# Padded loads, an earlier first sigmoid and a fourth row slot in an attention and two feed-forward kernel

### Which function is being tuned?

```python
for t in range(S):                      # q, k, v, f_logit: (4, 8, 768, 48)
    state = f[:, :, t, :, None] * state + np.einsum('bhd,bhe->bhde', k[:, :, t], v[:, :, t])   # f = sigmoid(f_logit)
    y[:, :, t] = np.einsum('bhd,bhde->bhe', q[:, :, t], state)
x = y.transpose(0, 2, 1, 3).reshape(3072, 384)
h = x @ w_in                            # 384 x 2048
x = (h * tanh(softplus(h))) @ w_out     # 2048 x 384
x = (sigmoid(x @ w_gate) * (x @ w_val)) @ w_out2   # 384 x 1536 twice, 1536 x 384
```

### What does the change do?

The host lays q, k and the gate logits out with the pads in place (0, 0 and 30), so each load is one transfer of 128 partitions in place of two of 48, and the memsets of these tiles go; those of `qt` and `wide` move to GpSimd. A one-column sigmoid runs first on ScalarE. At the hand-over the second layer's first sigmoid, product and split are done ahead of the copies of the last sums, and TensorE waits for those copies tile by tile, at the projections that overwrite the banks. The output gets a fourth row slot and a store semaphore for each slot; the very last tile's middle copy is done by VectorE. No other buffer is moved.

```diff
-ZEROED = 15
+SLOT = [[0, 1, 2], [3, 0, 1]]
+USES = [[(t, c) for t in range(TP) for c in range(KC) if SLOT[t][c] == slot] for slot in range(KC + 1)]
+ZEROED = 11
...
+        at = [top_of_glo]
+        row_spare = sb("row_spare", [P, TILE], F32, at)
+        assert at[0] <= nc.sbuf_usable_end, at
+        rows = [[rows_out[:, 0], rows_out[:, 1], rows_out[:, 2]], [row_spare[:, :], rows_out[:, 0], rows_out[:, 1]]]
...
+            def rows_of(src):
+                return src.rearrange("h r a t -> (h r) a t")
 
             def load_x(g, n):
-                load_pairs(xb[:, n % 2], f[g], x_in[n % 2])
+                sp.dma_start(xb[:, n % 2], rows_of(f[g])).then_inc(x_in[n % 2], 16)
 
             def load_k(g, n):
-                load_pairs(kb[:, n % 3], k[g], k_in[n % 3])
+                sp.dma_start(kb[:, n % 3], rows_of(k[g])).then_inc(k_in[n % 3], 16)
 
             def load_q(g, n):
-                load_pairs(qb[:, n % NCH], q[g], q_in[n % NCH])
+                sp.dma_start(qb[:, n % NCH], rows_of(q[g])).then_inc(q_in[n % NCH], 16)
...
-            for load, set_, count in ((load_x, zeroed, 1), (load_k, zeroed, 2), (load_q, pads_done, 1)):
-                sp.wait_ge(set_, count)
-                for n in range(2):
+            for n in range(2):
+                for load in (load_x, load_k, load_q):
                     load(n, n)
-            load_v(0, 0)
+                if n == 0:
+                    load_v(0, 0)
...
             def store(p, t):
                 for c in range(KC):
 
-                    sp.wait_ge(o_done, (p * TP + t) * KC + c + 1)
+                    if isinstance(p, int) and t == TP - 1 and c == 1:
+                        sp.wait_ge(last_done, 1)
+                    else:
+                        sp.wait_ge(o_done, (p * TP + t) * KC + (c if isinstance(p, int) and t == TP - 1 and c > 1 else c + 1))
                     sp.dma_start(out[c * P:(c + 1) * P, bass.ds(p * PASS + t * TILE, TILE)],
-                                 rows_out[:, c, :]).then_inc(stored, 16)
-
-            with sp.Fori(0, NPASS) as p:
+                                 rows[t][c]).then_inc(stored[SLOT[t][c]], 16)
+
+            with sp.Fori(0, NPASS - 1) as p:
                 for t in range(TP):
                     store(p, t)
-            sp.wait_ge(stored, 16 * NPASS * TP * KC + 16)
+            for t in range(TP):
+                store(NPASS - 1, t)
+            for slot in range(KC + 1):
+                sp.wait_ge(stored[slot], 16 * NPASS * len(USES[slot]) + 16)
...
-            pool.memset(qb[:, :, :, :], 0.0).then_inc(pads_done, 1)
             pool.memset(ident[:, :], 0.0).then_inc(const_done, 1)
             pool.memset(causal[:, :], 1.0).then_inc(const_done, 1)
-
-            pool.memset(consts[:, 8:9], 0.0).then_inc(stored, 16)
+            pool.memset(qt[:, :, :, :], 0.0).then_inc(pads_done, 1)
+            pool.memset(wide[:, :, :], 0.0).then_inc(pads_done, 1)
+
+            for slot in range(KC + 1):
+                pool.memset(consts[:, 3 + 4 * slot:4 + 4 * slot], 0.0).then_inc(stored[slot], 16)
...
+            act.wait_ge(zeroed, 1)
+            act.activation(consts[:, 14:15], consts[:, 13:14], ACT.Sigmoid)
             act.wait_ge(zeroed, ZEROED)
+            act.wait_ge(pads_done, 2)
             run_a(act, 5, 4, attention)
...
             def mish(p, i):
+                if isinstance(p, int) and (p, i) == (NPASS, 1):
+                    act.wait_ge(g_ready, NPASS * N1)
+                    sigmoid(0, 0)
+                    product_high(0, 0)
...
-                act.wait_ge(stored, (p * TP + t) * (16 * KC) + 16)
                 for c in range(KC):
-                    act.activation(rows_out[:, c], acc[t * KC + c][:, :], ACT.Copy).then_inc(o_done, 1)
+                    if isinstance(p, int) and (p, t, c) == (NPASS - 1, TP - 1, 1):
+                        continue
+                    uses = USES[SLOT[t][c]]
+                    act.wait_ge(stored[SLOT[t][c]], (p * len(uses) + uses.index((t, c))) * 16 + 16)
+                    act.activation(rows[t][c], acc[t * KC + c][:, :], ACT.Copy).then_inc(o_done, 1)
 
             def glu(p, i):
                 if (at := back(p, i, 2, N2, NPASS)) and at[1] >= N2 - TP:
                     sums_out(*at)
+                if isinstance(p, int) and (p, i) == (0, 0):
+                    return
...
-            dve.memset(xb[:, :, :, :], 30.0).then_inc(zeroed, 1)
-            dve.memset(kb[:, :, :, :], 0.0).then_inc(zeroed, 1)
-
+            dve.memset(consts[:, 13:14], 0.0).then_inc(zeroed, 1)
             dve.memset(gate[:, :], 0.0).then_inc(zeroed, 1)
-            for t in (first, last, wide, qt[:, :, 0, :], qt[:, :, 1, :]):
+            for t in (first, last):
                 dve.memset(t[:, :, :], 0.0).then_inc(zeroed, 1)
             dve.memset(halves, 0.0).then_inc(zeroed, 1)
             dve.memset(consts[:, 0:1], 0.5).then_inc(zeroed, 1)
@@ -604,7 +624,6 @@
             dve.memset(halves[HALF:P, 1:2], 1.0).then_inc(zeroed, 1)
             dve.memset(last[:, :, C:C + 1], 1.0).then_inc(zeroed, 1)
             dve.wait_ge(zeroed, ZEROED)
-            dve.wait_ge(pads_done, 1)
...
-                dve.memset(xb[:, 0], 30.0).then_inc(padded_again, 1)
-                dve.memset(kb[:, 0], 0.0).then_inc(padded_again, 1)
                 dve.memset(kv, 0.0).then_inc(kv_done, 1)
-                dve.wait_ge(padded_again, 2)
...
-            run(dve, NPASS, N2, 0, 0, product)
+            def mish(p, i):
+                for lag, do in ((0, silu), (1, low), (0, cubic), (0, finish)):
+                    if at := lag_b(p, i, lag):
+                        do(*at)
+                if isinstance(p, int) and (p, i) == (NPASS, 1):
+                    product(0, 0)
+                if (at := lag_b(p, i, LOOK + 1)) and at[1] >= N1 - TP:
+                    sums_low(*at)
+
+            run(dve, NPASS, POS1, LOOK + 1, LOOK + 1, mish, 2)
+
+
+            run(dve, NPASS, N2, 1, 0, product, 1)
+
+            uses = USES[SLOT[TP - 1][1]]
+            dve.wait_ge(acc2_done, NPASS * N2)
+            dve.wait_ge(stored[SLOT[TP - 1][1]], ((NPASS - 1) * len(uses) + uses.index((TP - 1, 1))) * 16 + 16)
+            dve.tensor_copy(rows[TP - 1][1], acc[(TP - 1) * KC + 1][:, :]).then_inc(last_done, 1)
...
+                if isinstance(p, int) and (p, j) == (0, 0):
+                    pe.wait_ge(x2lo_done, ((NPASS - 1) * TP + t + 1) * KC)
...
-                if isinstance(p, int) and (p, i) == (0, 1):
-                    pe.wait_ge(x2lo_done, NPASS * TP * KC)
...
-    def by_chunk(x):
+    def by_chunk(x, pad):
 
         x = x.reshape(B, PAIRS, 2, NCH, C, D)
-        return np.ascontiguousarray(x.transpose(0, 3, 2, 5, 1, 4)).reshape(B * NCH, 2, D, PAIRS, C)
+        rows = np.full((B * NCH, 2, HALF, PAIRS, C), pad, np.float32)
+        rows[:, :, :D] = x.transpose(0, 3, 2, 5, 1, 4).reshape(B * NCH, 2, D, PAIRS, C)
+        return rows
```

More of the change, by code:

```diff
@@ L196, in attention_mlp_mlp @@
         scan_done, carried, zq_done, sums_done = sem("scan_done"), sem("carried"), sem("zq_done"), sem("sums_done")
-        padded_again = sem("padded_again")
         redo_y, redo_yt, redo_hi = sem("redo_y"), sem("redo_yt"), sem("redo_hi")
@@ L208, in attention_mlp_mlp @@
         gate_done, val_done, sig_done, p_done = sem("gate_done"), sem("val_done"), sem("sig_done"), sem("p_done")
-        phi_done, p_ready, acc2_done, o_done, stored = sem("phi_done"), sem("p_ready"), sem("acc2_done"), sem("o_done"), sem("stored")
+        phi_done, p_ready, acc2_done, o_done, stored = sem("phi_done"), sem("p_ready"), sem("acc2_done"), sem("o_done"), [sem(f"stored{i}") for i in range(KC + 1)]
+        last_done = sem("last_done")
         N1 = J1 * TP
@@ L261, in unit1 @@
                 load_w(unit, (in_unit(w_in, unit // 2), out_unit(w_out1, unit // 2))[unit % 2])
-            def load_pairs(tile, src, in_):
-                for par in range(2):
-                    sp.dma_start(tile[par * HALF:par * HALF + D], src[par]).then_inc(in_, 16)
+            def rows_of(src):
+                return src.rearrange("h r a t -> (h r) a t")
             def load_x(g, n):
-                load_pairs(xb[:, n % 2], f[g], x_in[n % 2])
+                sp.dma_start(xb[:, n % 2], rows_of(f[g])).then_inc(x_in[n % 2], 16)
             def load_k(g, n):
-                load_pairs(kb[:, n % 3], k[g], k_in[n % 3])
+                sp.dma_start(kb[:, n % 3], rows_of(k[g])).then_inc(k_in[n % 3], 16)
             def load_q(g, n):
-                load_pairs(qb[:, n % NCH], q[g], q_in[n % NCH])
+                sp.dma_start(qb[:, n % NCH], rows_of(q[g])).then_inc(q_in[n % NCH], 16)
             def load_v(g, n):
@@ L323, in redo_loads @@
                     sp.wait_ge(redo_free, g + 1)
[L324 to L328, removed]
+                    for tile, src in ((xb, f), (kb, k), (qb, q)):
+                        sp.dma_start(tile[:, 0], rows_of(src[bass.ds(g, 1)].squeeze(0))).then_inc(redo_in, 16)
```

(28 more changed lines are left out.)

### What did one profiled run look like?

How to read it: one execution, slowest core, us unless ns; L and a number is a source line. 1 busy time by engine, 2 the same in 40 slices (tenths; PEclk the granted TensorE clock), 3 DMA queues, 4 the chain that set the end, 5 groups by cost and what they waited for, 6 DMA issues and landing times.

```text
span 1029.4 us, 14241 instructions
## 1 busy us (share of the span) xinstructions
PE 995.9 (97%) x4917; PEld 821.0 (80%) x4917; DVE 535.3 (52%) x753; ACT 511.9 (50%) x865; POOL 134.0 (13%) x146
## 2 busy tenths in 40 slices
PE   3999999999999999999999899999999999999997
PEld 3988988788878888778887788888888888888885
DVE  7999995766667666687777422222222222222221
ACT  3666666777787777787777311211321122221112
POOL 2232233200000000034444500000000000000000
PEclk9999999999999999999999999999999999999999
DMA  4556541100000000001111100000100000000001
GB/s 142 166 154 176 152 139 40 39 1 1 0 1 0 0 0 0 0 24 48 53 46 47 39 1 0 1 1 1 62 0 0 0 0 25 37 0 1 1 1 62
DMA packets 35338, 37.54 MB, mean 36 GB/s; under 512 B 4064, under 2 KB 26080, under 8 KB 35296
## 3 DMA queue, kind: packets, MB, share of 16 engines
q1 hardware_dynamic: 35296, 36.98, 12.0%
HBM read 32.24 MB, written 4.72 MB: 36 GB/s over the span
## 4 chain that ended last, share of the span: by engine, by line
PE 88%; DVE 7%; issue 3%; ACT 2%; DVEq 0%; DMA 0%; ACTq 0%; SPq 0%
PE banks L820 27%; PE banks L822 27%; PE banks L821 26%; PE banks L844 2%; PE banks L859 2%; DVE suffix L644 2%; DVE prefix L661 1%; PE banks L864 1%; PE banks L876 1%; DVE xlo L694 1%; PE banks L849 0%; DVE xlo L785 0%; PE banks L886 0%; DVE probs L678 0%; PE banks L871 0%
## 5 line engine op out<-in xcount | busy, mean ns | idle before, releaser
L820 PE MATMUL banks<-xhi,whi 128*128 (+1 forms) x720 | 285.3, 396 | 2.6 <-DVE xlo L785 2.6
L822 PE MATMUL banks<-xhi,wlo 128*128 (+1 forms) x720 | 283.4, 394 | 0.0
L821 PE MATMUL banks<-xlo,whi 128*128 (+1 forms) x720 | 281.1, 390 | 0.0
L820 PE MATMUL banks<-ghi,whi 128*128 128x512 f32 x504 | 199.8, 396 | 5.4 <-DVE glo L634 5.0
L805 DVE TENSOR_TENSOR prod<-prod,banks 128x512 f32<-128x512 f32 x72 | 49.5, 687 | 292.1 <-PE banks L822 292.1
L822 PE MATMUL banks<-ghi,wlo 128*128 128x512 f32 x504 | 197.7, 392 | 0.0
L821 PE MATMUL banks<-glo,whi 128*128 128x512 f32 x504 | 196.3, 390 | 0.0
L822 PEld LDWEIGHTS banks<-xhi,wlo 128*128 128x128 f32 x720 | 135.4, 188 | 32.3
L820 PEld LDWEIGHTS banks<-xhi,whi 128*128 128x128 f32 x720 | 135.5, 188 | 31.8 <-DVE xlo L785 3.0
L821 PEld LDWEIGHTS banks<-xlo,whi 128*128 128x128 f32 x720 | 135.7, 188 | 30.9
L564 ACT ACTIVATE prod<-banks 128x512 f32<-128x512 f32 x72 | 43.1, 598 | 189.6 <-PE banks L822 189.6
(11 more groups left out here) (70 smaller groups left out, 953.4 us busy)
## 6 DMA issues: line engine op xcount, KB each, us to landing
raw<-w_out_dram SPq DMA_DIRECT2D x28, 192.0 KB, 2.4
xb<-f_dram SPq DMA_DIRECT2D x48, 96.0 KB, 2.5
kb<-k_dram SPq DMA_DIRECT2D x48, 96.0 KB, 2.3
qb<-q_dram SPq DMA_DIRECT2D x48, 96.0 KB, 2.2
vb<-v_dram SPq DMA_DIRECT2D x24, 192.0 KB, 2.4
out_dram<-rows_out SPq DMA_DIRECT2D x18, 256.0 KB, 2.1
raw<-w_in_dram SPq DMA_DIRECT2D x16, 192.0 KB, 2.7
raw<-w_gate_dram SPq DMA_DIRECT2D x12, 192.0 KB, 2.4
```

Source lines behind the costliest of these rows:

```text
L820: pe.matmul(ps, hi, xh, start=first, stop=False)
L821: pe.matmul(ps, hi, xl, start=False, stop=False)
L822: return pe.matmul(ps, lo, xh, start=False, stop=last)
```

### How long did it take before?

| what | value |
|---|---|
| time, median of 3 (lowest to highest) | 1032.58 us (1029.32 to 1032.74) |
| profiled execution: time, span | 1031.78 us, 1029.4 us |
| PE busy | 995.9 us (97%) |
| DVE busy, ACT busy | 535.3 us (52%), 511.9 us (50%) |
| window 0 to 10 us: PE, DVE, ACT busy | 0.00, 7.24, 2.12 us |
| window 560 to 600 us: PE busy, granted clock | 36.68 us, 0.96 |
| window 600 to 1000 us: PE busy, matmuls, granted clock | 400.00 us, 1741, 1.00 |
| landing of a load of xb, kb, qb; of an output store | 2.5, 2.3, 2.2; 2.1 us |

### What was predicted before the run?

PE was taken to bound the feed-forward stages and DVE the attention stage; start 3.5, hand-over 4.0 and end 1.7 less 0.5 for fuller loads made 8.7 us off 1032.58, so 1023.9 us, range 1019.5 to 1027.5.

### What happened to the run time?

Change in run time: -1.0%.

The kernel with the change took 1021.47 us (median of 4, 1019.90 to 1022.03), the kernel before beside it 1032.66 us: ratio 0.9899, interval 0.9877 to 0.992, so 11.2 us faster. In a second comparison it took 1021.30 us against 1032.45, ratio 0.9895 (0.988 to 0.991).

The account below looks back on a forecast made before the run.

Parts of the forecast that it names:

- the hand-over: Between the two layers: TensorE's 2.6 us wait for the last copies and 1.4 us of clock loss go, 4.0 us gained.
- the start: Before the first sigmoid: loads bring the pads, no memset precedes them, sigmoid at 3.7 instead of 7.24 us, 3.5 us gained.
- the end: After the last matmul: a spare slot starts one copy at once, DVE shares the rest, about 1.7 us gained.
- the charge for fuller loads: Attention stage: loads carry a third more bytes, DMA share rises from 0.57 to about 0.7, 0.5 us lost.
- a chain from it: At the start: what follows the first sigmoid is a chain from it, so its 3.5 us counted as gained.
- The rival of the forecast: Attention stage: fuller loads arrive late, delay DVE 0.5 us in each of 24 chunks, 12 us, 1035.8 us; slower given 0.03.

Follow-up runs that it names:

- The three parts alone: Three kernels, each the kernel before with only the start, the hand-over or the end changed: 1028.78, 1027.92 and 1029.42 us against 1031.05.
- the best version: The kernel with the change plus 25 and 9 idle matmuls, last copies into unread xhi columns, last store issued by ScalarE: 1018.16 us against 1032.80.

### Why was the prediction right?

The forecast was 1023.9 us with a range of 1019.5 to 1027.5, and faster with a chance of 0.88; 1021.47 us were measured, and 1021.30 in a second comparison. The main cause of the measured outcome is that the change removed time in the three stretches that the forecast had named. Of the 11.7 us of span between the two profiles, 5.5 us lie in the start (3.7 from the earlier first sigmoid, 1.5 from first chunks that ran at a higher TensorE clock, 0.3 in small shifts up to the 24th chunk), 4.4 us at the hand-over, where TensorE no longer waits, and 1.8 us behind the last matmul. From the 24th chunk to the last projection of the first layer both kernels take 428.8 us. Of the forecast's terms, the hand-over and the end were right to within half a us, the start was too small, and the charge for fuller loads did not show. The last two errors have the same sign, so the result is 2.4 us better than the forecast.

**The hand-over, forecast 4.0 us, measured 4.4 in the profiles.** The forecast was that TensorE's wait of 2.6 us for the last copies goes, and with it a stretch of matmuls at the low clock (0.43 us apart instead of 0.23). It priced that stretch at 1.4 us by taking nine steps of 0.23 us from 3.44 us; but between the starts of nine matmuls lie eight steps, 1.84 us, and the price is 1.6 us. From the last projection to the last matmul the profile had 447.72 us before and 443.34 after. The wait is the sure part, 2.8 us. The low clock behind it is a matter of chance: of five profiles with this wait three had it (447.7 to 447.8 us for that stretch) and two did not (446.2 us). The forecast took one execution's low clock for a fixed cost, and that this pair of profiles gave the full 4.4 us is in that part luck. Two half-changes show what removes the wait. With TensorE waiting for all copies again, and the rest of the change in place, the kernel took 1025.82 us, 4.5 us more, and TensorE was idle for 2.6 us; with the copies ahead of the second layer's first sigmoid again it took 1025.86 us, and TensorE was idle for 2.2 us.

**The end, forecast 1.7 us, measured 1.8.** The forecast was that a spare slot lets one of the last copies start at once, while the others still wait for earlier stores. From the last matmul to the end of the span it is 6.78 us before and 4.95 after; with the end changed alone, 4.9 us. The first of the last copies starts 0.43 us behind the last matmul's start instead of 2.18, and the other two do wait for stores.

**The start, forecast 3.5 us, measured 5.5 at the last projection.** The first sigmoid moved as forecast, from 7.24 to 3.50 us (what had released it was the last of VectorE's memsets, on a few columns of `last`, and not a pad, but it stood behind those of the pads). The step that was off is the sentence that what follows is a chain from it, which lets everything shift by the same amount. It is a chain, but its links have no fixed length: the first chunks go through TensorE while its clock is at the low level. Eight score matmuls take 3.75 us there and 1.97 at full clock. In the two profiles the second scores still start 3.77 us earlier, the third 5.23: the second chunk took 2.90 us for its scores before, at a granted clock of 0.50 from 22 to 24 us, and 1.97 after. A second profile of the same kernel with the change had slow second scores (3.22 us), and its gain up to the last projection was 4.15 us instead of 5.49. The number of slow chunks changes with the execution: one with the whole change in its first profile, three in a profile with only the hand-over changed, whose start is the code of the kernel before. Matmuls over zeros that keep TensorE busy nearly all the time from 1.4 us until the second scores show the cost: they took 4.75 us off the kernel before (1032.80 to 1028.05 us), though nothing else was changed, and 3.05 us off the kernel with the change (1021.30 to 1018.25 us). The low clock at the start cost the kernel before some 1.7 us more by these medians, which with 3.74 makes 5.4 of the 5.5 us. That difference is smaller than the uncertainty of either gain (3.1 to 5.9 us for the first), so its typical size is argued; what is shown is the mechanism, and 1.46 us of it in these two profiles. Nor is it settled why the early start leaves less time at the low clock. With the start changed alone the clock rose later than in the profile of before, and the gain was only 2.3 us. The three parts alone gave 2.3, 3.1 and 1.6 us, together 7.0, but the whole gave 11.2 twice. The parts were measured on another chip than the second comparison of the whole change, and there the kernel before had a median of 1031.05 us, elsewhere 1032.5 to 1032.8. That may hide 1.4 to 1.75 us of each part's gain; whether it is all of the difference stays open, since the whole change was not run beside the parts.

**The charge for fuller loads, forecast 0.5 us, measured none.** With 48-row loads after the first use of each buffer the stretch from the third to the 24th gate sigmoid took 127.70 us, with the padded loads 127.54. VectorE was busy for 49.9 of 51 us in both kernels, and the profiles before and after show no wait of it for a load between 20 and 140 us. The rival of the forecast, fuller loads that delay each chunk and end at 1035.8 us, fell with it. The single transfer is even a gain: with the first loads in two halves of 64 rows each pair holds the issuing queue for 1.22 us in place of 0.38, and the first gate sigmoid came 0.97 us later, the second 1.50. That kernel took 1022.58 us, 1.3 us more.

### What carries over to other kernels?

Where a kernel starts with a chain through short matmul groups, TensorE's clock is part of the chain, and matmuls without a use, on a zeroed tile into a free bank, from the first microseconds on and in the gaps, can be worth as much as a restructuring: 4.75 us on the kernel before and 3.05 us on the changed one, for a few added lines. Pads in the DRAM layout cost bytes and save memsets, transfers and waits at the start; here, where VectorE bounds the stage and the loads are issued two chunks ahead, the added bytes cost nothing measurable. At a hand-over between two layers, put each wait at the instruction that overwrites or reads, and then look for the wait that steps into its place: each half alone left over 2 us.

### What did the runs show of the hardware?

TensorE's low clock comes and goes between executions of the same code. In the profiles it is seen in doubled times of matmuls (0.43 us between starts instead of 0.23, 3.75 us for eight scores instead of 1.97) and, apart from the first slow groups, in a granted clock of 0.50. The same idle time of 2.6 us was followed by matmuls at the low clock in three profiles and at full clock in two. The kernel before spread from 1028.19 to 1035.00 us over all its runs, the whole change from 1019.90 to 1022.03, and the best version from 1018.00 to 1018.30; these are 53, 8 and 4 executions, so part of the difference is their number. The Trainium skill, page "TensorE: Matmul & The Clock Gate", section "What's actually happening", calls the ramp run-variable and tells of one kernel with 6, 11 or 14 slow matmuls at its start; the runs agree, with one to three chunks here. It also holds the ramp to be under 1% of a typical kernel, and that is so (4.75 of 1033 us), yet it is more than the change gained at the hand-over (4.38 us) or at the end (1.83).

Matmuls over zeros, with results that are never read, raised the clock: with 25 of them ahead of the first scores these took 1.89 us, without them 3.75.
